# Attention: q turned head by head with ordinary float32 products straight from the loaded tile

**Profiler page.** How to read it: one execution, slowest core, us unless ns; L and a number is a source line. 1 busy time by engine, 2 the same in 40 slices (tenths; PEclk the granted TensorE clock), 3 DMA queues, 4 the chain that set the end, 5 groups by cost and what they waited for, 6 DMA issues and landing times.

```text
span 1464.1 us, 25176 instructions
## 1 busy us (share of the span) xinstructions
PE 1377.7 (94%) x8290; PEld 1133.1 (77%) x8291; DVE 905.3 (62%) x1525; ACT 444.3 (30%) x768; POOL 297.8 (20%) x354
## 2 busy tenths in 40 slices
PE   4677789999999999999999999999999999999997
PEld 4566678878888888777788888888888888888886
DVE  3667876777577775466765556555665556655551
ACT  3665222223222223244422124222232222321231
POOL 0054445444444443222010001100001000010011
PEclk9978799999999999999999999999999999999999
DMA  9993366767567766389975441744408444044420
GB/s 347 335 331 121 105 175 192 230 193 216 160 182 212 206 178 173 122 273 337 340 192 184 148 149 49 210 178 151 154 27 234 153 150 165 14 180 151 151 80 29
DMA packets 132434, 262.69 MB, mean 179 GB/s; under 512 B 20200, under 2 KB 85736, under 8 KB 126208
## 3 DMA queue, kind: packets, MB, share of 16 engines
q1 hardware_dynamic: 72928, 200.20, 41.0%
q10 hardware_dynamic: 48224, 31.71, 8.4%
q0 software_dynamic: 11200, 29.69, 6.2%
HBM read 179.44 MB, written 51.73 MB: 158 GB/s over the span
## 4 chain that ended last, share of the span: by engine, by line
PE 76%; DVE 7%; issue 6%; DMA 5%; ACT 2%; DVEq 2%; ACTq 1%; SPq 0%; another core or an unknown queue 0%; POOL 0%; POOLq 0%
PE ps L1715 31%; PE ps L1695 17%; PE ps L1557 10%; PE ps L1543 10%; PE ps L1685 2%; PE ps L1574 1%; PE ps L1523 1%; DMA mixes<-mix 1%; DMA vt<-in_v 1%; PE ps L1599 1%; DVE ew L1042 1%; DVEq L1307 1%; DMA wraw<-in_moe_w_out 1%; PE ps L1727 1%; DVE ht L1223 1%
## 5 line engine op out<-in xcount | busy, mean ns | idle before, releaser
L1715 PE MATMUL ps<-a_hi,st 128*128 128x512 f32 x1344 | 421.5, 389 | 0.7 <-DVE u L1460 0.5
L1715 PEld LDWEIGHTS ps<-a_hi,st 128*128 128x128 f32 x1344 | 252.4, 188 | 53.9 <-DVE a_lo L1418 0.9
L1695 PE MATMUL ps<-wo,shi 128*128 128x512 f32 x816 | 255.6, 395 | 6.4 <-DVE slo L1427 5.6
L1715 PE MATMUL ps<-a_lo,st 128*128 128x512 f32 x672 | 261.4, 389 | 0.0
L1543 PE MATMUL ps<-ew,xhi 128*128 (+1 forms) x640 | 202.8, 399 | 5.0 <-DVE xlo L1148 5.0
L1557 PE MATMUL ps<-ew,hhi 128*128 (+1 forms) x640 | 200.8, 396 | 5.4 <-DVE hlo L1230 5.3
L1695 PEld LDWEIGHTS ps<-wo,shi 128*128 128x128 f32 x816 | 154.3, 190 | 43.1 <-DVE slo L1427 5.4
L740 POOL DMA_INDIRECT out<-ot,out_tok x36 | 35.9, 998 | 722.1 <-ACT ot L910 716.9
L1695 PE MATMUL ps<-wo,slo 128*128 128x512 f32 x408 | 161.5, 396 | 0.0
L1543 PEld LDWEIGHTS ps<-ew,xhi 128*128 128x128 f32 x640 | 122.9, 193 | 31.7 <-issue 6.3
L1557 PEld LDWEIGHTS ps<-ew,hhi 128*128 128x128 f32 x640 | 121.9, 191 | 32.5 <-issue 7.1
(11 more groups left out here) (242 smaller groups left out, 1829.8 us busy)
## 6 DMA issues: line engine op xcount, KB each, us to landing
st<-mixes SPq DMA_DIRECT2D x48, 1792.0 KB
raw<-in_moe_w SPq DMA_DIRECT2D x64, 512.0 KB
hq<-h ACTq DMA_DIRECT2D x160, 128.0 KB
mixes<-mix SPq DMA_DIRECT2D x24, 512.0 KB, 8.4
xg<-xs ACTq DMA_DIRECT2D x146, 64.0 KB
kt<-in_k SPq DMA_DIRECT2D x8, 1152.0 KB, 9.8
vt<-in_v SPq DMA_DIRECT2D x8, 1152.0 KB, 12.8
qt<-in_q SPq DMA_DIRECT2D x8, 1152.0 KB, 8.6
```

Source lines behind the costliest of these rows:

```text
L1695: last = mm(ps[:, 4 + m, :], s[:, rows], wo[f // 2][:, w, f % 2], start=(f == 0 and w == 0 and s is shi[slot]), stop=(f == GC - 1 and s is ...
L1715: last = mm(bank_of(f, idx), st[f % 2][:, at:at + 128], x[:, idx, k, :], start=(k == 0 and w == 0 and x is a_hi), stop=(k == 1 and w == 1))
```

**Starting point.**

- median of 3 executions: 1460.73 us (1458.27 to 1464.31)
- profiled execution, span: 1464.1 us
- TensorE busy: 1377.7 us, 94%
- VectorE busy: 905.3 us, 62%
- ScalarE busy: 444.3 us, 30%
- DMA, over the span: 179 GB/s mean
- mean granted TensorE clock: 0.969
- first and last transpose of q: 14.9 and 141.8 us

**Task.**

```python
# q, k, v: (batch 8, heads 8, seq 576, head_dim 64), float32
kv = np.einsum('bhsd,bhse->bhde', k, v)
out = np.einsum('bhsd,bhde->bhse', q, kv)
rms = np.sqrt(np.mean(out * out, axis=-1, keepdims=True) + 1e-06)
x = out / rms * g_norm            # then (tokens 4608, 512)
# stage 2: top-1 mixture of 8 experts (512 -> 1024 -> 512), float32
# stage 3: gated unit (512 -> 1536 -> 512), float32
```

**Patch.** ScalarE's copy into `qp` goes, and the tile and its semaphore with it. For each of the two groups of a pair, TensorE takes `qt` in the place of `qp`: eight products per slot, each with a head pair's 64 columns (128 partitions) as the stationary side and the 128x128 identity as the moving side, which write alternately partitions 0 to 63 and 64 to 127 of bank 2. The load of q two batches ahead now waits for TensorE to have turned the pair (`pe_qt`) in place of the copy.

```diff
@@ SyncE
                     if s == (J * (b - 1) + 1) // 2:
-                        sp.wait_ge(qp_made, s)
+                        sp.wait_ge(pe_qt, s)
                         load(qt, q_v, b, q_in)
@@ ScalarE
-                if s < S:
-                    wait(act, pe_qt, s - 1)
-                    for b in sorted({2 * s // J, (2 * s + 1) // J}):
-                        if 2 * s <= J * b or s == 0:
-                            act.wait_ge(q_in[b % 2], 16 * (b // 2 + 1))
-                    made = qp[:, s % 2].rearrange("p j (h d) -> p j h d", h=PAIRS)
-                    if 2 * s // J == (2 * s + 1) // J:
-                        b, j = 2 * s // J, 2 * s % J
-                        last = nc.scalar.copy(made, qt[:, b % 2, :, DH * j:DH * j + 2 * DH].rearrange("p h (j d) -> p j h d", j=2))
-                    else:
-                        for n in range(2):
-                            b, j = (2 * s + n) // J, (2 * s + n) % J
-                            last = nc.scalar.copy(made[:, n], qt[:, b % 2, :, DH * j:DH * j + DH])
-                    last.then_inc(qp_made, 1)
@@ TensorE
-                    pe.wait_ge(qp_made, o + 1)
+                    for b in sorted({2 * o // J, (2 * o + 1) // J}):
+                        if 2 * o <= J * b:
+                            pe.wait_ge(q_in[b % 2], 16 * (b // 2 + 1))
                     wait(pe, qt_kept, o)
                     for jj in range(2):
-                        for hp1 in range(2):
-                            at = 128 * (2 * jj + hp1)
-                            last = nc.tensor.transpose(ps[:, 2, at:at + 128], qp[:, o % 2, jj, 128 * hp1:128 * hp1 + 128], ident[:])
+                        b, j = (2 * o + jj) // J, (2 * o + jj) % J
+                        for hp in range(PAIRS):
+                            at = 128 * (2 * jj + hp // 2)
+                            last = mm(ps[DH * (hp % 2):DH * (hp % 2) + DH, 2, at:at + 128], qt[:, b % 2, hp, DH * j:DH * j + DH], ident[:], start=True, stop=True)
                     last.then_inc(pe_qt, 1)
```

More of the change, by code:

```diff
@@ L162, in moe_program @@
     xb = att("xb", [128, RING, HALF], F32)
-    qp = att("qp", [128, 2, 2, D // 2], F32)
     kvs = att("kvs", [128, 2, 2, DH], F32)
@@ L348, in moe_program @@
         bias_step = sem("bias_step")
-        qp_made = sem("qp_made")
         pe_kv, pe_kvt, pe_m, pe_qt, pe_out = (sem(n) for n in ("pe_kv", "pe_kvt", "pe_m", "pe_qt", "pe_out"))
```

**Forecast.** Loads were taken to bound attention up to about 110 us, then the TensorE, ScalarE and VectorE chain. 6 us from the last nine slots plus 4 us from the loaded part minus 2 us from ScalarE gave 8 us more: 1469 us, range 1453 to 1492.

**Outcome.** Change in run time: +1.3%.

The kernel became slower: 1480.45 us (1478.95 to 1484.00) against 1461.20 us (1458.27 to 1464.31), each the median of four executions; ratio 1.013, 95% interval 1.0111 to 1.015, so 19.3 us. The profiled execution of before is its slowest (span 1464.1 us) and that of after its fastest (span 1477.1 us), so the traces show 13.0 us of that.

The account below looks back on a forecast made before the run.

Parts of the forecast that it names:

- What the stage gains or loses was to show whole: Attention stage, about 15 to 142 us: what follows waits for its end, so its gain or loss shows whole.
- The two column halves were to run side by side: TensorE's turning of q: eight products make four rounds, 1.3 us a slot, 0.64 us more, 23 us or more over 36 slots.
- Most of the added time was to hide while the loads set the pace: Attention stage up to about 110 us: most of TensorE's added 23 us hides in its idle 8.6 of 32 us.
- 4 us of the loaded part: Loaded part of the attention stage: 4 us show, for a later q load and four times the instructions.
- 6 us of the last nine slots: End of the attention stage, after the loads: nine slots at 0.64 us more each show 6 us.
- A q load released later: Loaded part of the attention stage: the later q load shares 4 us with four times the instructions.
- 2 us were to come back from ScalarE's copy: ScalarE in the attention stage: removing some 22 us of copying mostly frees idle time and returns 2 us.
- That the halves do not overlap: Rival, turning of q: 2.6 us a slot, TensorE no longer fits beside the loads, near 1505 us; one chance in six.
- That the additions all fall into TensorE's gaps: Rival, attention stage: additions hide while the shorter ScalarE chain brings each slot forward 0.3 us, 1450 us; faster given 0.16.

**Why the direction was right and the size wrong.**

**Main cause.** TensorE's turning of q became longer, because transposes gave way to ordinary float32 products. With these products alone, the copy and the early release kept, the kernel took 1481.34 us against 1460.19, 21.2 us slower, which is the whole loss of the change (1480.45 against 1461.20, 19.3 us). The transposes of a slot took 0.66 us (1.11 at the lower clock), the products take 1.09 us (1.98); over the stage the busy time went from 28.8 to 46.0 us, 17.2 us more, and the last block of attention output started 16.6 us later. That these two numbers are so near is no proof that each slot paid its share: with four full-width products the turning was busy 15.7 us longer, and in the one execution traced, the fastest of five, the stage ended only 2.3 us later. Why one execution hides it and the others don't, no run shows.

**What the stage gains or loses was to show whole.** Nearly so. The stage ended 16.6 us later and the expert stage's second products began 17.0 us later, but ended only 11.2 us later in the two profiled executions, which differ by 13.0 us in span.

**The two column halves were to run side by side, at 1.3 us a slot, 0.64 us more.** The halves do overlap: their instructions start in pairs 7 ns apart, and four products of 128 columns took 1.16 us where eight of 64 took 1.09 us. The size was too high: 0.43 us more at the full clock and 0.87 us (1.98 - 1.11) at the lower, 17.2 us in all where 23 had been said. It was scaled from sixteen products with 72 moving columns in 0.73 us. That time holds some 0.22 us that the last instruction takes to finish, which comes once however many rounds there are; from round to round the starts were 62.5 ns apart, which scaled to 128 columns gives 111 ns, near the 109 measured. The Trainium skill, "TensorE: Matmul & The Clock Gate", section "Part 3: Packing small matmuls — row/col tiling", says that products on different column tiles of the array run at the same time; the pairs 7 ns apart agree.

**Most of the added time was to hide while the loads set the pace.** This is the step that failed. It was read from a DMA share of 0.90 beside a TensorE that was idle 8.6 of 32 us, and the sum let 4 us of the loaded part show (for what does not hide, for the later load of q and for the added instructions together) and 6 us of the last nine slots, 8 us net. The runs showed it the other way round. In the traced pair of before and after, the 28th of 36 turnings started 16.6 us late and the last one 16.4 us late: all of the delay came from the part under the loads, none from the last nine slots (with the products alone 11.9 and 15.1 us). And with the products in the first 27 slots only, the kernel was 16.4 us slower, where 4 us had been allowed, of the 21.2 us of all 36.

The trace of before speaks against the pace of the loads too. The chain of work that ended last, between 20 and 107 us, with its two longest pieces:

```profile
by line: issue 25.9%; DMA vt<-in_v 21.0%; PE ps L1574 20.7%; PE ps L1523 16.9%; PE ps L1599 16.8%; ACT sq L767 2.1%; ACT qp L776 2.0%; PE ps L1609 1.6%; DVE xb L1170 1.4%; DVE ew L1048 1.4%; ACT qT L791 1.4%; DVE ssum L1178 1.4%; DVE r_scan
...
3.34 18.23 DMA vt<-in_v
...
43.74 4.43 issue
```

The 21.0% of v are one piece, 18.23 us of 87, the first load, which is over at 21.6 us; after it no load is on the chain, and TensorE's products with `kvx` (L1574), its products of k and v (L1523) and its transposes (L1599) are over half of it. A quarter is "issue", for which the profile names no cause, and a load could stand behind some of that. The loads were no independent pace: each is asked for when its buffer comes back, so they slid with the slots (with the products alone the last q was asked for at 112.66 us for 104.34).

How the 16.4 us come about is open in part. In the trace of that run the 27th turning started 5.1 us late and the 28th 10.8 us, with a stop of 4.8 us between them in the middle of TensorE's products, where the kernel has no wait. Such stops (over 0.3 us each, between 20 and 160 us) make up 9.7 us before, 15.0 in that run, 15.8 with the late release alone and 18.3 in the changed kernel. So a part of the loss is not the length of the turnings but a longer standing still, and no run tests what causes it.

**A q load released later was to cost a part of the 4 us.** By itself it is larger: with the release alone moved, the kernel took 1469.18 us against 1460.19, 9.0 us. The third q was asked for at 32.07 us for 25.40. But it seems not to add in full to the products: products, copy and late release together gave a ratio of 1.0137 (1.0075 to 1.0198), where the sum of both would be 1.022, itself uncertain by 0.3%. Asking for k and v ahead of q in the changed kernel gave 1474.60 us against 1460.19, ratio 1.0103 (1.0082 to 1.0123); against 1.013 (1.0111 to 1.015) that is about 4 us back, and the intervals overlap, so that this much of the loss belongs to the queue is likely and not shown.

**2 us were to come back from ScalarE's copy.** It gave nothing that the runs can see: with the copy put back the ratio was 1.0137, without it 1.013, the former uncertain by 0.6%, so 2 us would not show. ScalarE's wait for the turned q grew from 19.2 to 43.4 us, so the 22 us of copying became waiting.

**The rivals.** That the halves do not overlap (1505 us, one chance in six) is ruled out by the 1.09 us. That the additions all fall into TensorE's gaps (1450 us) is ruled out by the 16.4 us of the run with the products in 27 slots.

**What stays open.** With four full-width ordinary products in place of eight half-width ones, TensorE needs as long a slot (1.16 us), and yet the ratio was only 1.0089 (1.0061 to 1.0117), against 1.0152 (1.0131 to 1.0173) for the eight, measured on another chip; against the eight with the copy and the late release, on the same chip (1.0137, 1.0075 to 1.0198), the intervals overlap. By the medians the head-by-head form costs some 9 us that the busy time doesn't explain. It has twice the instructions; whether that is what costs, no run isolates.

**What to carry to other kernels.**

A DMA share near 0.9 does not say that an engine beside it has room. Where each load is asked for when a buffer comes back, engine and loads are one loop, and added work in it can show nearly whole; look at when the next loads are asked for and at whether loads stand on the chain that ended last, not at how busy the queues are. When a short group of products is scaled to another shape, scale the distance of the starts and add the time of the last instruction once. And before a copy is removed to take data from its source, ask which engine's form of work changes with it, and which buffer it used to free early: here 22 us of copying on an engine with slack was exchanged for 17 us on the engine that every slot waits for.

**What the runs showed of the hardware.**

- A 128x128 float32 turn costs 0.66 us for four as transposes and 1.16 us for four as ordinary products by the identity (two MATMUL instructions each), a ratio of 1.76, both at the full clock of 2.4 GHz. From start to start it is 109 ns for a transpose and 223 ns (two instructions of about 112) for a product, a ratio of 2.0. The Trainium skill, "TensorE: Matmul & The Clock Gate", section "Terms", states that the transpose mode is four times faster for float32; here it is 1.76 times as a time of four in a row and 2.0 times from start to start, with the weight loads running beside the products, and the measurement decides.
- Two products of 64 stationary columns on different column halves start 7 ns apart, and the next two 109 ns later.
- With the loads asked for later the granted clock was lower: with the release alone moved, it was 0.68 between 60 and 107 us where it had been 0.82, and the same transposes were busy 32.0 us for 28.8. Over the whole program all four executions had a mean granted clock of 0.964 to 0.968, the seven of the kernel before 0.969 to 0.974.
- With the longer products it was higher: 0.975 to 0.978 in the four executions with the products alone and 0.976 to 0.980 in the four of the changed kernel, where the products with `kvx` were busy 31.0 us for 33.0.
- TensorE stood still for 3 to 5 us at a time in the middle of a group of products with no wait in the kernel, 2.89 us after eleven of sixteen instructions in the rows above.
